# Two weights and w_out brought in by smaller pieces, 13 warm-up pairs, and new orders on every engine

### What is the reference?

```python
q_s = np.exp(q - np.max(q, axis=-1, keepdims=True))
q_s = q_s / (np.sum(q_s, axis=-1, keepdims=True) + 1e-09)
k_s = np.exp(k - np.max(k, axis=2, keepdims=True))
k_s = k_s / (np.sum(k_s, axis=2, keepdims=True) + 1e-09)
kv = np.einsum('bhsd,bhse->bhde', k_s, v)            # 4 batches, 8 heads, 576 rows, 64 wide
x = np.einsum('bhsd,bhde->bhse', q_s, kv)            # then as 2304 x 512
...
h = (x @ w1) * (x @ w2) @ w3                         # 512 -> 1024 -> 1024
x = h @ w_out                                        # -> 512
...
for e in range(4):                                   # second mixture, p are normalised shares
    out += p[:, e:e + 1] * (np.maximum(x @ w1[e], 0.0) @ w2[e])
```

### What was edited?

The first two rows of w_out come in two transfers of one row (rows are 128x512 elements), the rest in three of two rows; the pieces 0 and 1 of w3 come in halves of 512 elements, each split into high and low part by itself. The products of these two pieces are written row by row (`w_first`), with waits by half and by row. In the list of PE all eight rows of piece 0 stand ahead of all rows of piece 1. The warm-up has 13 matmuls for 20. The lists of transfers and of all engines up to the fourth block of the first mixture are new, and so is the split of the work on the pieces among ACT, DVE and POOL.

```diff
-    WARM = 20
+    WARM = 13
...
+        W_OUT_PIECES = ((0, 1), (1, 2), (2, 4), (4, 6), (6, 8))
+        HALF = KF // 2
...
-        W3_HI_ACT, W3_HI_POOL = (0, 1, 3, 4, 6, 7), (2, 5)
-        W3_LO_DVE, W3_LO_POOL = (0, 1, 2, 3, 5, 6, 7), (4,)
-        WOUT_HI_ACT, WOUT_HI_POOL = (1, 2, 3), (0,)
-        W_COPY_ACT, W_COPY_DVE = (1, 5), (0, 2, 3, 4, 6, 7)
+        W3_HI_ACT, W3_HI_POOL = ((0, 0), (0, 1), (1, 0), (1, 1), 2, 3, 4, 5, 7), (6,)
+        W3_LO_DVE, W3_LO_POOL = ((0, 0), (0, 1), (1, 0), (1, 1), 4, 5, 6, 7), (2, 3)
+        WOUT_HI_ACT, WOUT_HI_POOL = (2, 3, 4), (0, 1)
+        W_COPY_ACT, W_COPY_DVE = (0, 1, 2, 4, 5, 7), (3, 6)
...
+            def w3_half(m, half):
+                cols = slice(half * 512, half * 512 + 512)
+                sp.dma_start(w3_stage[m][:, cols], moe_w3t[m][:, cols]).then_inc(w3_in[m] if half else w3_half_in[m], 16)
...
             w_out(0)
-            w3_piece(0)
             w_out(1)
+            w3_half(0, 0)
+            w3_half(0, 1)
             w_out(2)
             w_out(3)
-            w3_piece(1)
+            w_out(4)
+            w3_half(1, 0)
+            w3_half(1, 1)
+            w3_piece(3)
             w3_piece(2)
...
             w_out_hi(0)
-            w3t_part_hi(2)
+            w_out_hi(1)
             mix_rows(0)
+            w3t_part_lo(2)
             query_shift(0)
+            w3t_part_lo(3)
             query_shift(1)
-            w3t_part_lo(4)
+            query_shift(2)
             query_norm(0)
             query_norm(1)
...
+            def w_first(m, c0, c1):
+
+                for c in range(c0, c1):
+                    if c % HALF == 0:
+                        pe.wait_ge(*w3t_split((m, c // HALF)))
+                    pe.wait_ge(wout_split, wout_of(c) + 1)
+                    last = three(W_BANKS[m], w3t[HI][:, m, c, :], w3t[LO][:, m, c, :], wout[HI][:, c, :], wout[LO][:, c, :],
+                                 c == 0, c == KF - 1)
+                    if c == KF - 1:
+                        last.then_inc(w_ready, 1)
...
-            w_part(0, 0, 4)
-            w_part(1, 0, 4)
+            w_first(0, 0, 8)
+            w_first(1, 0, 8)
             w_part(2, 0, 4)
             w_part(3, 0, 4)
-            w_part(4, 0, 2)
-            key_transpose(0, 0, 2)
-            w_part(4, 2, 4)
-            key_transpose(0, 2, 3)
-            query_transpose(0, 0, 3)
-            w_part(5, 0, 1)
+            w_part(4, 0, 4)
+            query_transpose(0, 0, 2)
+            key_transpose(0, 0, 1)
...
             attend(5, 1)
             mix_out(0, 0, 1)
-            mix_s2(1)
-            mix_a12(2)
             mix_s3(1)
...
```

More of the change, by code:

```diff
@@ L132, in attention_then_two_mixtures @@
         w3_in = [sem(f"w3_in{m}") for m in range(KF)]
-        wout_in = [sem(f"wout_in{j}") for j in range(KF // 2)]
+        w3_half_in = [sem(f"w3_half_in{m}") for m in range(2)]
+        wout_in = [sem(f"wout_in{j}") for j in range(5)]
         probs_in, stored = sem("probs_in"), sem("stored")
+        W_OUT_PIECES = ((0, 1), (1, 2), (2, 4), (4, 6), (6, 8))
+        HALF = KF // 2
         WARM_SET, EPS_SET, REST_SET = 1, 5, 9
@@ L211, in w3t_split, with wout_of @@
             return count_in(W3_LO_POOL, m, w3t_lo_pool) if m in W3_LO_POOL else count_in(W3_LO_DVE, m, w3t_lo_dve)
+        def wout_of(c):
+            return next(j for j, (c0, c1) in enumerate(W_OUT_PIECES) if c0 <= c < c1)
         def wout_hi(j):
@@ L313, in mix_piece @@
                 if m == 0:
-                    sp.wait_ge(*w3t_split(0))
+                    sp.wait_ge(*w3t_split((0, 1)))
                 else:
@@ L323, in _ @@
             w_out(0)
-            w3_piece(0)
             w_out(1)
+            w3_half(0, 0)
+            w3_half(0, 1)
             w_out(2)
             w_out(3)
-            w3_piece(1)
+            w_out(4)
+            w3_half(1, 0)
+            w3_half(1, 1)
+            w3_piece(3)
             w3_piece(2)
+            queries(0)
+            sp.dma_start(pr[:], probs).then_inc(probs_in, 16)
             queries(1)
-            queries(0)
-            w3_piece(3)
+            w3_piece(6)
+            queries(2)
+            w3_piece(4)
             keys(0)
             w3_piece(5)
-            w3_piece(4)
+            queries(3)
+            values(0)
             w3_piece(7)
-            sp.dma_start(pr[:], probs).then_inc(probs_in, 16)
+            mix_piece(0)
             keys(1)
-            queries(2)
-            mix_piece(0)
             values(1)
-            w3_piece(6)
-            values(0)
-            queries(3)
+            queries(4)
             keys(2)
-            queries(4)
+            queries(5)
             values(2)
+            keys(3)
+            values(3)
             mix_piece(1)
-            keys(3)
-            queries(5)
-            values(3)
             for m in range(2, KF):
@@ L503, in w_out_hi @@
             def w_out_hi(j):
+                c0, c1 = W_OUT_PIECES[j]
                 pool.wait_ge(wout_in[j], 16)
-                nc.gpsimd.tensor_scalar(wout[HI][:, 2 * j:2 * j + 2, :], wout_raw[:, 2 * j:2 * j + 2, :], 1.0, 0.0,
+                nc.gpsimd.tensor_scalar(wout[HI][:, c0:c1, :], wout_raw[:, c0:c1, :], 1.0, 0.0,
                                         ALU.mult, ALU.add).then_inc(wout_hi_pool, 1)
@@ L517, in _ @@
             w_out_hi(0)
-            w3t_part_hi(2)
+            w_out_hi(1)
             mix_rows(0)
+            w3t_part_lo(2)
             query_shift(0)
+            w3t_part_lo(3)
             query_shift(1)
-            w3t_part_lo(4)
+            query_shift(2)
             query_norm(0)
             query_norm(1)
-            w3t_part_hi(5)
-            query_shift(2)
+            query_shift(3)
+            w3t_part_hi(6)
+            weight_form(0, A12)
+            query_norm(2)
+            query_norm(3)
@@ L527, in _ @@
+            weight_form(0, A22)
+            query_shift(4)
+            weight_sum(0, 0)
             weight_form(0, A11)
-            weight_form(0, A12)
-            weight_sum(0, 0)
             weight_sum(0, 2)
-            query_norm(2)
-            query_shift(3)
+            query_shift(5)
+            weight_form(0, S3)
             weight_sum(0, 1)
+            weight_form(0, S1)
+            query_norm(4)
+            weight_sum(0, 3)
+            weight_form(0, S4)
             weight_form(0, S2)
-            weight_form(0, S3)
@@ L536, in _ @@
[L536 to L542, removed]
+            query_norm(5)
+            form_hi(0, B21)
+            form_lo(0, B21)
+            form_hi(0, B22)
+            form_lo(0, T3)
+            t_form(0, T2)
             weight_sum(1, 0)
+            form_hi(1, B21)
+            form_lo(1, B21)
             weight_sum(1, 2)
-            query_shift(5)
@@ L546, in _ @@
-            form_hi(0, B21)
             weight_sum(1, 1)
+            form_lo(0, T1)
             weight_sum(1, 3)
[L549 to L555, removed]
+            form_hi(1, T2)
+            form_hi(1, T4)
             form_lo(1, T2)
             form_lo(1, T4)
-            form_hi(2, B22)
+            t_form(2, T1)
+            t_form(2, T3)
@@ L559, in _ @@
             form_hi(2, T3)
-            form_hi(2, T1)
-            t_form(2, T4)
+            form_lo(2, T1)
+            form_lo(2, T3)
             form_hi(2, T4)
+            form_lo(2, T4)
             weight_form(1, A11)
-            form_lo(2, B22)
+            weight_form(1, A12)
+            weight_form(1, S1)
             weight_form(1, S2)
-            weight_form(1, S1)
-            weight_form(1, S3)
-            weight_form(1, A12)
             weight_form(1, A22)
             weight_form(1, S4)
+            weight_form(1, S3)
@@ L624, in w3t_part, with w3t_half @@
                                      ACT.Copy).then_inc(w3t_hi_act, 1)
+            def w3t_half(m, half):
+                act.wait_ge(w3_in[m] if half else w3_half_in[m], 16)
+                cols = slice(half * 512, half * 512 + 512)
+                nc.scalar.activation(w3t[HI][:, m].rearrange("p c n -> p (c n)")[:, cols], w3_stage[m][:, cols],
+                                     ACT.Copy).then_inc(w3t_hi_act, 1)
             def w_out(j):
+                c0, c1 = W_OUT_PIECES[j]
                 act.wait_ge(wout_in[j], 16)
-                nc.scalar.activation(wout[HI][:, 2 * j:2 * j + 2, :], wout_raw[:, 2 * j:2 * j + 2, :], ACT.Copy).then_inc(wout_hi_act, 1)
+                nc.scalar.activation(wout[HI][:, c0:c1, :], wout_raw[:, c0:c1, :], ACT.Copy).then_inc(wout_hi_act, 1)
             def w_rows(m):
@@ L761, in slot @@
                 relu_c11(e)
-            w3t_part(0)
-            w_out(1)
+            w3t_half(0, 0)
+            w3t_half(0, 1)
             w_out(2)
             w_out(3)
-            w3t_part(1)
+            w_out(4)
+            w3t_half(1, 0)
+            w3t_half(1, 1)
+            w_rows(0)
+            w3t_part(2)
             w3t_part(3)
@@ L771, in _ @@
             w3t_part(4)
```

(323 more changed lines are left out.)

19 lines of the change are left out of this document (3 added, 16 removed), and 10 rows, old and new, of the table RING_ORDER.

### What does the profiler show before the change?

The page is one execution under the profiler, slowest core; times in us unless marked ns, Lnnn a source line. Parts: engine busy times, 40 slices in busy tenths (PEclk is TensorE's granted clock), DMA queues, the critical chain, the costliest instruction groups (busy, mean ns, idle before and its releaser), DMA issues.

```text
span 1116.7 us, 16903 instructions
## 1 busy us (share of the span) xinstructions
PE 1110.8 (99%) x6160; PEld 1022.0 (92%) x6160; DVE 692.5 (62%) x1086; ACT 306.5 (27%) x624; POOL 424.2 (38%) x529
## 2 busy tenths in 40 slices
PE   9999999999999999999999999999999999999998
PEld 8878999999999989998899988999889998899987
DVE  7879576767679875555555555555555555555555
ACT  4786512121223422221122211222112221122211
POOL 4985633234545552422324223242232422324210
PEclk9999999999999999999999999999999999999999
DMA  9730000000000100101001010010100101001013
GB/s 372 269 134 1 20 20 3 18 20 20 19 20 1 57 20 20 38 0 38 19 19 38 0 38 19 19 38 0 38 19 19 38 0 38 19 19 38 1 57 113
DMA packets 12606, 46.78 MB, mean 42 GB/s; under 512 B 1552, under 2 KB 1552, under 8 KB 11536
## 3 DMA queue, kind: packets, MB, share of 16 engines
q1 hardware_dynamic: 12560, 46.18, 11.6%
HBM read 41.46 MB, written 4.72 MB: 41 GB/s over the span
## 4 chain that ended last, share of the span: by engine, by line
PE 99%; DMA 0%; DVE 0%; issue 0%; POOL 0%
PE bank L1353 32%; PE bank L1355 32%; PE bank L1354 32%; PE bank L1397 1%; PE bank L1423 1%; PE bank L1410 1%; PE bank L1382 1%; DMA wout_raw<-in_moe_w_out 0%; DVE wout_lo L954 0%; DVE w3t_lo L944 0%; POOL wout_hi L505 0%; DVE acc L1165 0%
## 5 line engine op out<-in xcount | busy, mean ns | idle before, releaser
L1353 PE MATMUL bank<-xf,uf 128*128 128x384 f32 x966 | 324.0, 335 | 0.0
L1355 PE MATMUL bank<-xf,uf 128*128 128x384 f32 x966 | 323.4, 335 | 0.0
L1354 PE MATMUL bank<-xf,uf 128*128 128x384 f32 x966 | 323.0, 334 | 0.0
L1165 DVE SCALAR_TENSOR_TENSOR acc<-bank,pg,acc 128x512 f32<-128x512 f32 x270 | 202.8, 751 | 168.9 <-PE bank L1355 168.9
L737 ACT ACTIVATE hT<-bank 128x384 fp32r<-128x384 f32 x192 | 94.1, 490 | 497.9 <-DVE bank L1136 426.9
L1355 PE MATMUL bank<-u,hT 128*128 128x512 f32 x576 | 225.1, 391 | 0.0
L1354 PE MATMUL bank<-u,hT 128*128 128x512 f32 x576 | 224.9, 391 | 0.0
L1353 PE MATMUL bank<-u,hT 128*128 128x512 f32 x576 | 224.0, 389 | 0.0
L1353 PEld LDWEIGHTS bank<-xf,uf 128*128 128x128 f32 x966 | 181.3, 188 | 3.1 <-issue 0.9
L1354 PEld LDWEIGHTS bank<-xf,uf 128*128 128x128 f32 x966 | 181.3, 188 | 1.9
L1355 PEld LDWEIGHTS bank<-xf,uf 128*128 128x128 f32 x966 | 181.3, 188 | 0.0
(11 more groups left out here) (116 smaller groups left out, 1241.4 us busy)
## 6 DMA issues: line engine op xcount, KB each, us to landing
stage<-in_exp_w SPq DMA_DIRECT2D x16, 512.0 KB, 3.2
u_raw<-in_exp_w SPq DMA_DIRECT2D x15, 512.0 KB, 3.2
qb<-in_q SPq DMA_DIRECT2D x6, 768.0 KB, 11.2
kT<-in_k SPq DMA_DIRECT2D x4, 1152.0 KB, 11.4
out<-acc SPq DMA_DIRECT2D x18, 256.0 KB, 2.0
stage<-in_moe_w SPq DMA_DIRECT2D x8, 512.0 KB, 3.2
vb<-in_v SPq DMA_DIRECT2D x4, 1024.0 KB, 11.7
w_stage<-in_moe_w3t SPq DMA_DIRECT2D x7, 512.0 KB, 17.2
```

Source lines behind the costliest of these rows:

```text
L1165: nc.vector.scalar_tensor_tensor(acc[:, tile, :], O_BANK[t % TT], scale, acc[:, tile, :], ALU.mult, ALU.add).then_inc(acc_added, 1)
L1353: nc.tensor.matmul(ps, w_hi_, x_hi_, start=start, stop=False, skip_group_check=onto)
L1354: nc.tensor.matmul(ps, w_hi_, x_lo_, start=False, stop=False, skip_group_check=onto)
L1355: return nc.tensor.matmul(ps, w_lo_, x_hi_, start=False, stop=stop, skip_group_check=onto)
```

### How long did it take before?

| | |
|---|---|
| median time | 1119.04 us |
| profiled execution | 1118.54 us, span 1116.7 us |
| PE busy | 1110.8 us (99%), 6160 instructions |
| DVE / ACT / POOL busy | 692.5 / 306.5 / 424.2 us |
| granted TensorE clock | 1.00 in every stretch |
| chain that ended last | PE 99% |
| DMA in the first 22 us | 7.94 MB, mean 361 GB/s |

### What was expected?

TensorE, busy 99% of the span, was taken as the bound. Gains of 0.1 to 0.2, 0.5 and 1.2 us, less up to 0.5 and perhaps 0.2 us lost, made about -1.1 us: 1117.9 us, range 1115.6 to 1120.4.

### Did it help?

Change in run time: +0.14%.

The changed kernel takes 1120.78 us (median of 20 runs, 1118.82 to 1121.78); the kernel before took 1118.98 us in the same comparison (20 runs). The ratio is 1.0014, with a 95% interval of 1.0008 to 1.0020: slower by about 1.8 us. (The ratios here are of the means of the runs, the times their medians.) The profiled execution took 1121.10 us, 2.56 us more than the profiled one of before.

The account below looks back on a forecast made before the run.

Parts of the forecast that it names:

- the sum behind it: Whole kernel: gains at the head and from the new lists, less waits for low parts, near -1.1 us.
- The step that failed: Head, first product: the last two rows of w_out come as before, same bytes ahead; low part at 12.85 us.
- the strongest way to the other side: Head: TensorE, idle some 2 us between rows of w_out, runs 24 matmuls at half pace; costs 5.5 us, about 1123.5 us.
- The early start: Head: the first product starts earlier with half-size pieces, but needs all of w_out; gains only 0.1 to 0.2 us.
- the 6.4 us of the prediction: Head: first product starts at about 6.4 us instead of 8.83, with half-size pieces and 26 warm-up records instead of 40.
- A wait of 0.5 us for the low part of the third weight on GpSimd: Third weight: GpSimd's low part ready about 20.2 us, TensorE wants it near 19.8; up to 0.5 us lost.
- The new lists: TensorE's new order: fewer changes, about 0.5 us won, and shorter waits, counted as 1.2 us.
- fewer changes between products and transposes: TensorE's new list changes less often between products and transposes; about 0.5 us won.
- shorter waits: The 1.22 us wait ahead of the first output block and small waits of 0.1 us may shorten; counted as 1.2 us.

### Why was the prediction wrong?

The prediction was 1117.9 us, with a range of 1115.6 to 1120.4 us; measured were 1120.78 us, slower by 1.8 us and 0.4 us above the range. Slower by 0.14% still lies within the 0.2% that was given a chance of 0.60, but by luck: the sum behind it was a gain of 1.1 us.

**The main cause.** Halving the first transfers slowed the supply of w_out, which bounds the first product; the wait this opened on TensorE also cost it the clock. With whole transfers, and everything else of the change left in, the kernel took 1118.11 us; with the halves put alone into the kernel before it took 1120.78 us against 1118.67. The data rate from 4 to 8 us tells the two groups apart: 383, 373 and 366 GB/s in three profiled executions with whole pieces, 305, 303, 283 and 277 GB/s in four with halves.

**The step that failed** was that the last two rows of w_out come when they came before, because the same bytes stand ahead of them. The bytes were the same, but the time was not: the last low part was ready at 14.25 us instead of 12.85. Rows 2 and 3, which the sum does not name, came later still, on ScalarE at 9.13 us instead of 7.53, and TensorE stood idle for 2.12 us until their low part was there.

Two causes of the delay were told apart. SyncE issues one transfer after the other, at 0.40 to 0.43 us each in this stretch, and the halves put two more issues ahead of rows 2 and 3. Two small issues put there with whole pieces brought these rows 0.74 us later and the last rows 0.35 us, and the kernel took 1118.68 us, against 1118.11 without them. In the change the two delays against whole pieces were 1.49 and 1.36 us (9.13 against 7.64, 11.92 against 10.56). What is left, 0.75 and 1.0 us, goes with the pieces of 256 KB (2048 bytes to a partition) in place of 512 KB. These shares are estimates from one profiled execution of each kernel: with the list of transfers of the change, rows 2 and 3 reached ScalarE at 9.13, 9.52 and 10.13 us in the three executions profiled with it. Whether it is the row of a partition or the size of a transfer that counts was not tried. The Trainium skill, page "DMA: Bandwidth & Descriptors", section "Rules for kernel authors", tells you to join many small transfers into a large one; the trace agrees, 383 against 305 GB/s. The Trainium skill, page "DMA: Bandwidth & Descriptors", section "Specifications", gives 512 B as the smallest transfer at line rate; being above it did not keep the halves, with 2048 bytes to a partition, from being slower here.

**The clock was named, at the wrong price.** The prediction called a fall of the clock, after some 2 us of idle time between rows of w_out, the strongest way to the other side, at 5.5 us for 24 matmuls at half pace; in its sum it stood at nothing. The fall came: after 2.1 us of idle time there TensorE was granted 1.2 GHz from about 12.6 to 16.0 us. In the profiled execution it cost about 1.5 us: the eight matmuls that start from 12.53 up to 15.47 us took 3.37 us to 15.90, where 0.228 us each make 1.8. With the gap filled by warm-up matmuls the profiled execution kept 2.4 GHz, and the time was 1119.82 us; with 20 warm-ups for 13, which left the gap at 2.5 us, it was 1121.05. The runs of the change show the same split: the 6 of 20 at a mean granted clock of 1.000 have a median of 1119.7 us, the other 14 of 1121.1. So the clock is worth about 1.4 us, but only in such runs, and not in all of them: 3 of the 14 took 1119.7 to 1119.8 us. The Trainium skill, page "TensorE: Matmul & The Clock Gate", section "HAM oscillation — how this bites in real kernels", describes the pattern, short runs of matmuls between waits for transfers, which leave the clock low. The trace shows it once, with 0.50 granted after the 2.1 us.

In the profiled execution the 2.82 us at the head split so: with the last low part at 14.25 us, about 0.25 us from there to PE (in the kernel before, the first product began at 8.83 us behind a low part ready at 8.57) and six matmuls of 0.228 us, the second weight would start near 15.87 us instead of 14.52. That is 1.35 us for the later arrival; the other 1.47 us go with the clock. The stretch behind it took 0.26 us less than before, which makes the 2.56 us by which the two profiled executions differ. Had TensorE kept 2.4 GHz from 11.50 us on, the 18 matmuls left would have ended at about 15.7 us, so rows 2 and 3 and the last rows bound it nearly alike.

**What held.** The early start was worth nothing, for the reason given: the first product needs all of w_out, and the second weight stands wholly behind the first. The first product began 1.1 us earlier and ended 2.8 us later. It began at 7.75 us and not at the 6.4 us of the prediction, after 1.30 us of waiting for the low part of w3.

**What was mis-sized.** A wait of 0.5 us for the low part of the third weight on GpSimd was in the sum; none came, since the split of the rows ahead of it took 1.29 us and not 2.14, with 0.2 us to spare (22.58 against 22.79 us). The new lists were put at 1.7 us of gain (0.5 us for fewer changes between products and transposes, 1.2 us for shorter waits). From the second weight to the end the profiled executions differ by 0.3 to 0.6 us (1104.0 us in the kernel before, 1103.5 to 1103.8 with the new lists). One wait of 0.94 us near 105 us took the place of one of 1.22 us. With whole transfers the new lists gave 1118.11 us against 1118.56, a ratio of 0.9998 with an interval of 0.9989 to 1.0007, so over all runs a gain on the kernel before is not shown. The clock hides part of it: the 7 of these 11 runs at a mean granted clock of 1.000 have a median of 1117.91 us, 0.65 us below before, and the other 4 of 1119.06, while of the 33 runs of the kernel before 32 were at 1.000. So even with whole transfers the change loses the clock more often than the kernel before; which wait of it does so is not shown, since the profiled execution kept the clock. That 1117.91 us is also the predicted number is chance, since the terms of the sum came out otherwise.

### What carries over to other kernels?

Where a product needs a whole operand, look at when the last piece lands, not the first: cutting the first transfers in halves let TensorE start 1.1 us earlier and finish 2.8 us later, since the halves moved at 277 to 305 instead of 366 to 383 GB/s and more issues stood ahead of the later rows. The same bytes ahead do not mean the same time ahead; count the issues too. An early start followed by a wait can be worse than a late start without one, because the wait can take the clock with it. Filling the gap with matmuls kept the clock in 8 of 11 runs here; holding the first product back was not tried.

### What did the runs show of the hardware?

- In four profiled executions the granted clock fell from 2.4 to 1.2 GHz after TensorE, busy with warm-up or its first matmuls, had stood idle: for 2.12 us in the change, 2.46 us with 20 warm-ups, 2.35 us ahead of the first product with the two more issues, 3.03 us ahead of it with w_out alone in halves. With matmuls running without a gap it was at 2.4 GHz again from about 16.0, 16.0, 11.4 and 12.5 us.
- The fall does not happen in every execution of one kernel: 6 of 20 runs of the change show a mean granted clock of 1.000.
- With halved transfers the landing itself varies: the last low part of w_out was ready at 14.25, 14.95 and 14.42 us in three profiled executions with the same list of transfers.
- The pace of the same warm-up matmuls differs from one execution to the next: 26 records took 5.38, 5.77, 5.92, 4.80 and 5.34 us.
